# Top-32 attention feeding two feed-forward blocks: attention weights turned by a product with the diagonal of the inverse sums

## The diff under test

1. **Normalising by the product.** `norm` is gone. GpSimd writes a [128, 128] diagonal with the inverse sums (`set_diag`), and TensorE multiplies the raw exponentials with that diagonal instead of transposing them against the identity. The diagonal takes the place of the identity, which is rebuilt after the last unit.
2. **One slot later.** The turning of unit `u` moves from slot `u+2` to `u+3`, with the inverse and the copy back; `attend` moves from the start of slot `u+3` to its end, `copy_x` to slot `u+4`. The inverse stands second in VectorE's slot (it was fifth).
3. **Order on the engines.** On ScalarE the score copy comes after tanh. On GpSimd the difference of the previous chunk comes first, then the diagonal, then the low parts; the low part of k is cut into two halves that stand behind the low part of g; `sum_eps`, biases and x come last.
4. **Chunks after the attention** (chunk 123 on): the copy of h on ScalarE is gone, and VectorE takes the difference straight from PSUM and the low part.
5. **Loads.** The first weights are loaded one piece per two slots, each behind a wait for a scored unit. The first k and q are split over the first slots.
6. **y rows** are written into the places of the x tiles they came from, four tiles instead of one; both copies of a group stand together ahead of tanh.
7. **Second weights.** All but the first quarter of each are split during the second block, not in the last slots of the first.

```diff
             def turn_weights(u):
-                pe.wait_ge(normed, u.t + 1)
+                pe.wait_ge(diag_set, u.t + 1)
                 after(pe, turned_copied, u.t)
-                after(pe, tanh_done, next_chunk(u.t + 3) - 1)
+                after(pe, tanh_done, next_chunk(u.t + 3))
                 w = sc[:, u.t % 4, :]
                 for c in range(FULL):
-                    pe.transpose(ps[:, B_TURN, c * P:(c + 1) * P], w[:, c * P:(c + 1) * P], ident[:, :])
-                pe.transpose(ps[0:REST, rest_bank(u), REST_AT:BANK], w[:, FULL * P:S], ident[:, :]).then_inc(turned, 1)
+                    pe.matmul(ps[:, B_TURN, c * P:(c + 1) * P], w[:, c * P:(c + 1) * P], diag[:, :],
+                              start=True, stop=True)
+                pe.matmul(ps[0:REST, rest_bank(u), REST_AT:BANK], w[:, FULL * P:S], diag[:, :],
+                          start=True, stop=True).then_inc(turned, 1)
...
# TensorE, one slot
             for s in range(-1, LAST + 1):
-                done, old, new = unit(s - 3), unit(s - 2), unit(s + 1)
-                if done and done.ends_pair:
-                    attend(done)
+                exped_u, new = unit(s - 3), unit(s + 1)
                 if new:
                     scores(new)
                 if s in h_in:
                     h_step(h_in[s])
-                if old:
-                    turn_weights(old)
+                if exped_u:
+                    turn_weights(exped_u)
                 if s in y_in:
                     y_step(y_in[s])
+                if exped_u and exped_u.ends_pair:
+                    attend(exped_u)
...
# GpSimd
-            def norm(u):
+            def set_diag(u):
                 po.wait_ge(inverted, u.t + 1)
-                w = sc[:, u.t % 4, :]
-                nc.gpsimd.tensor_scalar(w, w, rinv[:, u.t % 2:u.t % 2 + 1], 1.0, ALU.mult, ALU.mult).then_inc(normed, 1)
+                after(po, turned, u.t)
+                nc.gpsimd.tensor_scalar(diag[:, :], ones_at[:, :], rinv[u.t % 2], None, ALU.mult).then_inc(diag_set, 1)
...
# VectorE
-                new, old, exped_u = unit(s), unit(s - 1), unit(s - 2)
+                new, old, exped_u = unit(s), unit(s - 1), unit(s - 3)
                 if new:
                     top(new, 0)
+                if exped_u:
+                    invert(exped_u)
                 if old:
                     top(old, 2)
                 if new:
                     drop(new, 0)
                 if old:
                     drop(old, 2)
-                if exped_u:
-                    invert(exped_u)
...
+                if h_in.get(s - 1, -1) >= EARLY:
+                    g_low_part(h_in[s - 1])
+                if h_in.get(s, -1) >= EARLY:
+                    difference(h_in[s])
...
# SyncE
-            for i in range(2 * FB):
-                load_weights(i)
...
+                if s in w_load_slot:
+                    load_weights(w_load_slot[s])
...
# ScalarE
             def copy_y(g, j):
                 sc_e.wait_ge(y_done, (g + 1) * FC)
-                after(sc_e, y_saved, (g * GN + j) * DMA)
-                high(y_rows[:, :], ps[:, B_Y + j, :]).then_inc(y_copied, 1)
+                high(y_rows[:, :, x_columns(tiles[g * GN + j])], ps[:, B_Y + j, :].rearrange("p (c n) -> p c n", c=KC)
+                     ).then_inc(y_copied, 1)
```

More of the change, by code:

```diff
@@ L97, in build @@
     LAST_GROUP = (GROUPS - 1) * FC
+    EARLY = sum(s <= T + 2 for s in h_slot)
     h_in = {s: i for i, s in enumerate(h_slot)}
@@ L158, in build @@
         ident = place("ident", [P, P])
+        diag = ident
+        ones_at = place("diagonal_ones", [P, P], U8)
         xt_at = at[0]
@@ L270, in build @@
         w_slot = {W_FROM + i: (2 * i, 2 * i + 1) for i in range(CPB * len(W_ORDER) // 2)}
+        w_load_slot = {2 * i + 2: i for i in range(2 * FB)}
         def weights_piece(n):
@@ L285, in w2_out_piece @@
             return wout_hi[:, c, :], wout_lo[:, c, :], wout_raw[:, c, :]
[L288 to L294, removed]
+        w2_in_at = {6: (0, 1), 7: (2, 3)}
+        w2_out_at = {8: (0, 1), 9: (2, 3)}
+        w2_in_late, w2_out_late = {}, {}
+        for fb in range(1, FB):
+            for n in (0, 1):
+                c = fb * CPB + 2 * n
+                w2_in_late[4 * fb - 4 + n] = (c, c + 1)
+                w2_out_late[4 * fb - 2 + n] = (c, c + 1)
         ROWS_AT = {2: 0, 3: 1, 4: 2, 5: 3}
@@ L390, in _ @@
                     sp.wait_ge(attended, EVENTS)
-                    sp.wait_ge(y_saved, CPB * DMA)
+                    for n in range(CPB):
+                        sp.wait_ge(y_saved[n], DMA)
                     load_rows(0, CPB)
@@ L396, in _ @@
                     load_w2_out((y_in[s - 1] - LAST_GROUP) // CPB)
-            sp.wait_ge(y_saved, TILES * DMA)
+            for n in range(RING):
+                sp.wait_ge(y_saved[n], (TILES - n + RING - 1) // RING * DMA)
             def save(g, n):
@@ L672, in w2_out_high @@
                 high(hi, raw).then_inc(w2o_high, 1)
-            for n in range(QRING):
-                q_high_part(n)
-                if n == 0:
-                    k_high_part(0, 0)
-                k_high_part(0, n + 1)
+            q_high_part(0)
+            k_high_part(0, 0)
             for s in range(-1, LAST + 1):
-                new, old, done = unit(s + 1), unit(s - 2), unit(s - 3)
+                new, old, exped_u, done = unit(s + 1), unit(s - 2), unit(s - 3), unit(s - 4)
+                if done and done.ends_pair:
+                    copy_x(done)
                 if old:
@@ L695, in _ @@
                         x_high_part(tile)
-                for n in q_load_slot.get(s - 1, ()):
+                if y_in.get(s - 1, 0) % FC == FC - 1:
+                    for j in range(GN):
+                        copy_y(y_in[s - 1] // FC, j)
+                if s in h_in:
+                    tanh_step(h_in[s])
+                if new:
+                    copy_scores(new)
+                if exped_u:
+                    copy_turned(exped_u)
+                if 0 <= s < QRING - 1:
+                    q_high_part(s + 1)
+                for n in q_load_slot.get(s, ()):
                     if n >= QRING:
                         q_high_part(n)
-                if 0 <= s and s + 4 < H:
-                    k_high_part(0, s + 4)
+                for h in K_FIRST.get(s, ()):
+                    k_high_part(0, h)
                 if s in k_slot:
@@ L730, in _ @@
                     after(sc_e, ff_done, g * FC + f - 1)
+                    if g == 0 and f == 0:
+                        for n in range(RING):
+                            sc_e.wait_ge(y_saved[n], (TILES - n + RING - 1) // RING * DMA)
                     high(g2_hi[:, f % 2, :], g2[:, f % 2, :]).then_inc(g2_high, 1)
@@ L921, in _ @@
+                if 0 <= s < QRING - 1:
+                    q_low_part(s + 1)
+                if s - 1 in k_slot:
+                    for half in (0, 1):
+                        k_low_part(*k_slot[s - 1], half, g_split, h_in[s - 1] + 1)
+                for n in q_load_slot.get(s + 1, ()):
+                    if n >= QRING and qgroups[n][0].tail:
+                        q_blank_part(n)
+                for n in w_slot.get(s - 1, ())[1:]:
+                    w_low_part(n)
                 if exped_u:
```

181 lines of the change are left out of this document (100 added, 81 removed).

## What the kernel has to compute

```python
# q, k, v: (4, 8, 576, 64)
scores = np.matmul(q, k.transpose(0, 1, 3, 2)) / np.sqrt(64)
kth = np.partition(scores, -32, axis=-1)[..., -32:-31]
scores = np.where(scores >= kth, scores, -1e9)
scores = scores - scores.max(axis=-1, keepdims=True)
attn = np.exp(scores)
attn = attn / (attn.sum(axis=-1, keepdims=True) + 1e-9)
x = np.matmul(attn, v).transpose(0, 2, 1, 3).reshape(2304, 512)
h = x @ moe_w_in                       # 512 -> 2048
y = (h - np.tanh(h)) @ moe_w_out       # 2048 -> 512
h = y @ moe2_w_in
g = np.where(h > 0, h, np.exp(np.minimum(h, 0)) - 1)
out = g @ moe2_w_out
```

## The kernel as it stood

| | us |
|---|---|
| median of 3 runs | 1504.14 (1501.82 to 1506.23) |
| the profiled execution, its own time | 1504.16 |
| its span, first to last instruction | 1502.3 |
| TensorE busy | 1220.8 (81%) |
| VectorE busy | 849.9 (57%) |
| ScalarE busy | 773.3 (51%) |
| GpSimd busy | 623.1 (41%) |

### Profiler output for the unedited kernel

One profiled execution on the slowest core, in us unless ns is written; L12 is line 12 of the kernel. 1 busy time (PEld: TensorE's weight loads), 2 busy tenths in 40 slices (PEclk: granted clock), 3 DMA queues, 4 the chain that ended last, 5 costly groups with the idle time before them and its releaser, 6 DMA issues.

```text
span 1502.3 us, 21851 instructions
## 1 busy us (share of the span) xinstructions
PE 1220.8 (81%) x7448; PEld 1016.0 (68%) x7448; DVE 849.9 (57%) x1796; ACT 773.3 (51%) x1792; POOL 623.1 (41%) x968
## 2 busy tenths in 40 slices
PE   1455577878877878888678888788999999999998
PEld 1344456657666667777566777677778888888887
DVE  4667776757878657877667788740442222222221
ACT  3456556656667656766665666653532222222221
POOL 1256535555545545544555545444522222222222
PEclk9855679989999879999898999999999999999999
DMA  8200002100001110001110000002410100101000
GB/s 264 74 12 12 7 20 60 43 25 16 12 26 51 51 34 15 12 26 31 52 55 9 27 13 14 18 29 71 148 63 0 56 1 21 36 1 42 1 29 14
DMA packets 45853, 55.93 MB, mean 37 GB/s; under 512 B 9136, under 2 KB 26544, under 8 KB 45744
## 3 DMA queue, kind: packets, MB, share of 16 engines
q1 hardware_dynamic: 45744, 54.55, 11.7%
HBM read 45.09 MB, written 9.44 MB: 36 GB/s over the span
## 4 chain that ended last, share of the span: by engine, by line
PE 36%; POOL 28%; issue 26%; ACT 4%; DVE 2%; SPq 2%; DMA 1%; POOLq 0%; ACTq 0%
PE ps L544 13%; PE ps L527 13%; POOL gT_lo L907 6%; POOL scores L898 6%; POOL gT_raw L902 5%; POOL qT_lo L861 3%; PE ps L497 3%; PE ps L464 2%; POOL kT_hi_over_lo L868 2%; POOL weight_sum_eps L893 2%; PE ps L447 1%; POOL xT_lo L880 1%; POOL exp_bias L886 1%; PE ps L483 1%; PE ps L436 1%
## 5 line engine op out<-in xcount | busy, mean ns | idle before, releaser
L776 DVE MAX8 best<-work 128x8 f32<-128x576 f32 x432 | 309.2, 744 | 0.2
L447 PE MATMUL ps<-ident,scores 128*128 128x128 f32 x576 | 107.9, 318 | 206.9 <-POOL scores L898 206.8
L447 PEld LDWEIGHTS ps<-ident,scores 128*128 128x128 f32 x576 | 74.8, 161 | 225.5 <-POOL scores L898 225.4
L950 POOL TENSOR_TENSOR elu_lo<-elu_h,elu_hi 128x512 fp32r<-128x512 f32 x72 | 92.9, 1290 | 317.6 <-ACT elu_hi L580 317.6
L785 DVE MATCH_REPLACE8 work<-best,work 128x576 f32<-128x576 f32 x288 | 214.0, 743 | 0.0
L907 POOL TENSOR_TENSOR gT_lo<-gT_raw,gT_hi 128x256 fp32r<-128x256 f32 x144 | 109.8, 762 | 200.3 <-ACT gT_hi L580 200.3
L836 DVE TENSOR_SCALAR exp_h<-exp_h 128x512 f32<-128x512 f32 x72 | 30.7, 427 | 269.6 <-ACT exp_h L728 269.6
L902 POOL TENSOR_TENSOR gT_raw<-gT_raw,tanh_h 128x256 f32<-128x256 f32 x144 | 106.1, 737 | 179.2 <-ACT tanh_h L647 178.8
L580 ACT ACTIVATE weights_T<-ps 128x512 f32<-128x512 f32 (+1 forms) x288 | 107.9, 428 | 131.5 <-PE ps L448 131.5
L483 PE MATMUL ps<-xT_hi,w_in_hi 128*128 128x256 f32 x576 | 165.8, 288 | 1.6 <-ACT weights_T L580 1.6
L602 ACT ACTIVATE scores<-ps 128x576 f32<-128x576 f32 x144 | 92.2, 641 | 143.0 <-PE ps L437 142.9
(11 more groups left out here) (73 smaller groups left out, 3083.7 us busy)
## 6 DMA issues: line engine op xcount, KB each, us to landing
kT_raw<-kT SPq DMA_DIRECT2D x64, 144.0 KB, 2.8
qT_raw<-qT SPq DMA_DIRECT2D x128, 64.0 KB, 2.2
w_in_raw<-w_in SPq DMA_DIRECT2D x8, 1024.0 KB, 6.6
w_out_raw<-w_out SPq DMA_DIRECT2D x8, 1024.0 KB, 7.2
ffn_rows<-y_rows SPq DMA_DIRECT2D x18, 256.0 KB, 2.0
v_rows<-v SPq DMA_DIRECT2D x16, 256.0 KB, 3.0
rows<-ffn_rows SPq DMA_DIRECT2D x4, 1024.0 KB, 5.9
out<-out_rows SPq DMA_DIRECT2D x16, 256.0 KB, 2.5
```

Of the source, the lines that this page charges most:

```text
L447: pe.transpose(ps[:, B_TURN, c * P:(c + 1) * P], w[:, c * P:(c + 1) * P], ident[:, :])
L776: nc.vector.max(best[:, u.t % 3, 1 + n * EIGHT:1 + (n + 1) * EIGHT], src).then_inc(done, 1)
```

## Timing with the edit

New time over old: 0.884, so faster.

The changed kernel takes 1329.84 us (median, 1327.96 to 1331.56) against 1505.12 us before in the same comparison: a ratio of 0.884, interval 0.882 to 0.886. The profiled execution took 1331.56, with a span of 1329.6. The forecast was 1334.

The account below looks back on a forecast made before the run. Before the last stage, bound by TensorE, no engine was full: a ring of waits held the slots. From 1504.16 us, -24 (start), -28 (19 slots), -104 (long stage), -14 (last chunks) made -170, so 1334 us; range 1280 to 1400.

Parts of the forecast that it names:

- The start: Start to the sixth unit, 60.6 us: the 18.18 us wait for the fourth q load goes; -24 us.
- The stage behind it: 19 slots without chunks, 131.4 us: VectorE's 4.97 us plus 0.48 bounds each slot; -28 us, bounds -36 and -8.
- TensorE becomes the bound: Long stage, 192 to 980.9 us: TensorE's slot of 5.30 us exceeds VectorE's 4.97; stage 685 against 789, -104 us.
- The price of the product: Turning on TensorE: five float32 products take 1.08 us a unit, +0.54 over transposes; other readings +0.10 or +0.74.
- The stalls: Long stage, on top of TensorE's 633 us: +33 for a clock of 0.95, about 19 for group changes and x.
- The diagonal on GpSimd: GpSimd, each unit: writing the diagonal takes about 0.25 us, about 0.3 with the hand-over, replacing norm's 0.75.
- The delay and the orders: Slot waits: the inverse's 168.2 us of waits go; from h to the next turning 2.1 us are left over.
- Last chunks: 21 chunks alone, 80.2 us: pace falls from 3.20 to 2.8 us, stage to 66; -14 us, bounds -16 and -4.
- Rival 1: Long stage: product nearly as cheap as the transpose (+0.10), VectorE bounds; -151 there, 1287 us in all; chance 0.17.
- Rival 2: Long stage: waits only move to another ring, quiet slot stays 5.59 us; -70 there, 1380 us in all; chance 0.25.
- Rival 3: Turning on TensorE: product at four times the transpose, 2.15 us; long stage +12, 1478 us in all; chance 0.03.
- Rival 4: Long stage: TensorE's clock falls to 0.65, the stage takes 993 us, the whole 1642 us; chance 0.03.

Follow-up runs that it names:

- loads_ahead: Changed kernel with the eight loads of the first weights issued ahead of the slot loop again, without waits: 1352.56 us.
- inverse_second: Kernel before with the delay by a slot, the changed kernel's orders on ScalarE and GpSimd, and the inverse second in VectorE's slot: 1352.33 us.
- norm_product: Against norm_later: TensorE turns the weights by plain float32 products with the constant identity instead of transposes: 1330.37 us.
- norm_later: Changed kernel with its slots kept, but GpSimd multiplies the weights by the inverse sum again and TensorE turns them by transposes: 1259.32 us.
- copy_first: Changed kernel with the score copy ahead of tanh on ScalarE, as before: 1374.29 us.
- delay_alone: Kernel before with inverse, norm, turning and copies back one slot later and attend at the slot's end, old orders on ScalarE and GpSimd otherwise: 1668.68 us.
- late_on_pool: Changed kernel with the last 21 chunks as before: copy of h on ScalarE, difference and low part on GpSimd: 1333.95 us.

## Looking back

### Why the prediction was right, point by point

**The start: right, shown.** -24.5 for -24. `loads_ahead` gives back 22.7 and puts the sixth score copy at the old time. The wait for q did not go, it fell to 5.56 us.

**The stage behind it: the right size (-26.2 for -28), its cause not shown.** I let VectorE's own work bound it once the inverse no longer waits for its sum. `inverse_second` has the delay and the inverse second, and takes 135.3 us there, no less than the 131.4 of before. So these parts don't give the 26 us without the rest of the change.

**TensorE becomes the bound: right, shown** by the stage view and by `norm_product` against `norm_later`.

**The price of the product: the wrong size, beyond its own upper bound.** I took 1.08 us for a turning with 0.64 to 1.28 as ends; it is 1.35. Eight instructions on the full array take 776.08 to 777.06, 0.98 us, 0.245 a product, near the side-by-side reading of attend (0.255), so the pace of the transposes was the wrong choice. The last product and the change to y's weights take 0.37 more. The transposes' stretch, 0.46, was less than the 0.54 taken. TensorE's pair is 11.17, not 10.59, and its work in the long stage 670.5 us, not 633: 37 us too little.

**The stalls: too many.** I kept 52 us on top of TensorE's work: 33 for a clock of 0.95, 19 for group changes and x. The clock came to 1.00, and TensorE was idle for 5.7 us of the stage. 46 us too much. The two errors cancel but for 9 us (37 - 46); the -104 against -112.7 is partly luck, and the 1334 with it.

**The diagonal on GpSimd: wrong, harmless.** I took some 0.25 us for 128 columns; it takes 0.61, nearly as long as the 576 columns of `norm`:

```profile
L943 POOL TENSOR_SCALAR ident<-diagonal_ones,bias_and_sums 128x128 f32<-128x128 uint8 x144 | 87.9, 610 | 115.2 <-DVE bias_and_sums L822 115.2
```

GpSimd is busy 394 us of 676, and the turning waits for the diagonal for 0.7 us in all.

**The delay and the orders: right in the sum, with a ring missed.** I looked for the ring from h over tanh and the score copy to the next turning, and gave it 2.1 us to spare. I didn't see that the score copy also waits for the turning of its own slot, for the place. The changed kernel is safe from it because tanh stands ahead of the copy and GpSimd's first step needs nothing of the slot; `copy_first` shows 44 us for the first alone. The steps from `delay_alone` to `inverse_second` show 117, 130 and 70 us for the order on ScalarE, the order on GpSimd and the inverse's place.

**Last chunks: right in the sum (-11.7 for -14), wrong in the split.** I read a pace of 3.20 from one chunk; the four behind it take 2.96 each. So the shorter chain could not win 0.37 us x 21 there, and the runs show 4.1 us for it. Most of the other part is the group change (4.1 us, of which `late_on_pool` keeps 3.8) and the end of the last group (2.6 us). The four y places, the order of the y copies and the moved second weights all bear on these, and no run parts them.

**The rivals.** Rival 1 (VectorE bounds) is out for this kernel, but it is what the quiet slots of `norm_later` became. Rival 2 has the right quiet slot, 5.59, for a wrong reason. Rival 3 is out: a turning takes 1.35 us, not 2.15. The Trainium skill, TensorE: Matmul & The Clock Gate, section Terms, says that the transpose mode is four times faster for float32. The rows don't bear that out: 1.35 against 0.46 is not quite threefold. Rival 4 is out: the clock rose. The same page of the Trainium skill, in Part 4: PE-mode transpose, says that a transpose doesn't count as busy for the clock in the way that a product does. With two turnings of 0.46 in a pair of 9.8 us no effect of this is to be seen: 0.99 in `norm_later` against 1.00.

### What to carry to other kernels

A step that moves a slot later takes its ring places with it: before moving it, list who waits for the places that it frees, and what stands behind that waiter on its engine. The delay alone cost 11% here; with three orders changed as well it gained 10%. Part a bundle before believing in its headline: the product with the diagonal, first in its name, cost 71 us, which the delay and its orders had paid for. Read a pace from several chunks, not from one. When a forecast adds an unknown price and a margin for stalls, check both against the trace; a right total can hide two errors of about 40 us.

### What the runs showed of the hardware

- A plain float32 product over the full array with 128 moving columns takes 0.245 us at full clock, as two instructions of 0.12 (776.08 to 777.06 for eight). The transpose took 0.11 (505.35 to 505.78 for four).
- Products of 64 weight columns on alternate halves of the array took half of that each (1.02 us for eight), which agrees with two of them running side by side.
- GpSimd needed 0.61 us for 128 columns with a uint8 input and a factor per partition, and 0.75 us for 576 float32 columns in place. Which of the input's type and a fixed share makes this was not tried.
